# Attention and two feed-forward layers: reordered splits of the first activation block, value sums ahead of a weight block, value loads issued one turn earlier

**Profile.** How to read it: one execution, slowest core, us unless ns; L and a number is a source line. 1 busy time by engine, 2 the same in 40 slices (tenths; PEclk the granted TensorE clock), 3 DMA queues, 4 the chain that set the end, 5 groups by cost and what they waited for, 6 DMA issues and landing times. The chain is left out here.

```text
span 848.5 us, 13133 instructions
## 1 busy us (share of the span) xinstructions
PE 837.1 (99%) x5208; PEld 816.1 (96%) x5208; DVE 543.1 (64%) x598; ACT 497.7 (59%) x701; POOL 311.4 (37%) x292
## 2 busy tenths in 40 slices
PE   7999999999999999999999999999999999999998
PEld 7779999899999999999999999999999999999998
DVE  4867666533233587768656777666677896778642
ACT  4876665554345454444435987887788654535432
POOL 6667686665455600000000485474555500000000
PEclk9999999999999999999999999999999999999999
DMA  8927676564646896454633355576464996645532
GB/s 193 217 71 214 195 249 182 185 212 163 214 150 211 292 388 222 159 217 154 227 115 100 115 182 181 203 229 213 156 206 169 329 402 216 215 171 202 199 118 75
DMA packets 97724, 167.83 MB, mean 198 GB/s; under 512 B 21632, under 2 KB 85632, under 8 KB 93056
## 3 DMA queue, kind: packets, MB, share of 16 engines
q1 hardware_dynamic: 82360, 156.08, 54.1%
q10 hardware_dynamic: 15304, 10.91, 4.7%
HBM read 96.21 MB, written 70.78 MB: 197 GB/s over the span
## 5 line engine op out<-in xcount | busy, mean ns | idle before, releaser
L1298 PE MATMUL ps<-xs,W 128*128 128x384 f32 x2304 | 407.9, 336 | 0.0
L1298 PEld LDWEIGHTS ps<-xs,W 128*128 128x128 f32 x2304 | 398.5, 188 | 4.7 <-issue 3.9
L1316 PE MATMUL ps<-xs,Tm 128*128 128x384 f32 x1968 | 343.9, 334 | 0.2 <-DVE xs L1035 0.2
L1316 PEld LDWEIGHTS ps<-xs,Tm 128*128 128x128 f32 x1968 | 340.7, 188 | 0.5 <-issue 0.5
L783 ACT ACTIVATE xs<-ops 128x768 fp32r<-128x768 f32 (+1 forms) x148 | 111.8, 828 | 161.3 <-PE ps L1316 161.3
L632 POOL TENSOR_TENSOR ops<-ops 128x384 f32<-128x384 f32 x48 | 61.9, 1289 | 318.8 <-DVE ops L1107 255.3
L1035 DVE TENSOR_TENSOR xs<-ops,xs 128x768 fp32r<-128x768 f32 (+1 forms) x148 | 130.3, 942 | 0.0
L1087 DVE SCALAR_TENSOR_TENSOR ops<-ps,t_a 128x768 f32<-128x768 f32 x48 | 45.9, 956 | 99.1 <-ACT t_a L807 98.9
L805 ACT ACTIVATE t_a<-ps 128x768 f32<-128x768 f32 x48 | 39.0, 813 | 94.4 <-PE ps L1298 94.4
L1120 DVE TENSOR_TENSOR X<-ps,X 128x768 f32<-128x768 f32 x41 | 38.7, 956 | 83.5 <-PE ps L1316 83.5
L1102 DVE SCALAR_TENSOR_TENSOR ps<-ps,t_b 128x768 f32<-128x768 f32 x48 | 46.4, 967 | 31.2 <-ACT t_b L830 31.2
(11 more groups left out here) (87 smaller groups left out, 617.8 us busy)
## 6 DMA issues: line engine op xcount, KB each, us to landing
gops<-ops SPq DMA_DIRECT2D x48, 1344.0 KB, 5.8
ops<-gops SPq DMA_DIRECT2D x36, 1536.0 KB, 6.8
X<-gops SPq DMA_DIRECT2D x22, 384.0 KB, 6.5
w_raw<-in_moe_w_in_dram SPq DMA_DIRECT2D x16, 512.0 KB, 5.0
t_raw<-in_moe_w_out_dram SPq DMA_DIRECT2D x6, 1024.0 KB, 11.1
out_dram<-y_out ACTq DMA_DIRECT2D x11, 384.0 KB, 2.6
k_raw<-in_k_dram SPq DMA_DIRECT2D x8, 288.0 KB
q_raw<-in_q_dram SPq DMA_DIRECT2D x16, 144.0 KB, 6.3
```

The source lines that it names most:

```text
L1298: last = mm(banks[:, tb, :], W[:, slot, part, c, f * P:(f + 1) * P], x[:, x_part, at:at + TB], start=c == 0 and s == 0, stop=c == KC - 1 a ...
L1316: last = mm(banks[:, d, :], Tm[:, t, part, j, d * P:(d + 1) * P], g[:, g_part, at * TB:(at + 1) * TB], start=at == 0 and s == 0, stop=at = ...
```

**Timings so far.**

| | before |
|---|---|
| median time of 3 runs | 850.87 us |
| profiled execution, own time | 850.67 us |
| its span | 848.5 us |
| PE busy | 837.1 us (99%) |
| DVE busy | 543.1 us (64%) |
| ACT busy | 497.7 us (59%) |
| POOL busy | 311.4 us (37%) |
| PE busy in 30 to 36 / 36 to 42 / 42 to 48 / 48 to 60 us | 6.00 / 5.52 / 4.43 / 11.58 us |
| PE busy in 80 to 120 / 120 to 160 / 160 to 200 / 200 to 300 us | 40.00 / 39.23 / 39.41 / 100.00 us |

**Task.**

```python
# attention: q, k, v are (4, 8, 576, 64); keys and values are averaged over groups of 8 rows
k_p = k.reshape(B, H, 72, 8, D).mean(axis=3); v_p = v.reshape(B, H, 72, 8, D).mean(axis=3)
scores = (1 / sqrt(D)) * q @ k_p.T
attn = exp(scores - max(scores)); attn = attn / (sum(attn) + 1e-9)
x = (attn @ v_p) as 2304 tokens x 512
# layer 1: h = x @ w_in (512 x 2048); g = h if h >= 1, 0 if h <= -1, else (h + 1)**2 / 4; x = g @ w_out
# layer 2: h = x @ w_in;              g = max(h, 0) + log1p(exp(-abs(h)));               out = g @ w_out
```

**Patch.**

- VectorE: the low part of piece 0 moves from ahead of turn 5 to a place within turn 5, behind the maximum and shift of unit 6.
- ScalarE: the high part of piece 1 moves within turn 6 from the front to behind the copies of the transposed weights, ahead of the exponentials of unit 7.
- GpSimd: the sums of value block 5 move ahead of the low part of the first weight block.
- ScalarE's queue: the load of the values of a unit between the matmuls is issued at the end of the turn that stores the unit before it, not in the next turn.

```diff
+FILL_LO_AT = 5
@@ GpSimd
             pool_values(FIRST - 4)
+            pool_values(FIRST - 3)
             lo_w(0, 0)
-            pool_values(FIRST - 3)
             pool_values(FIRST - 2)
             pool_values(FIRST - 1)
@@ ScalarE, turn(i)
                     copy_qk(i + 2)
-                if i == FILL_HI_AT[1]:
-                    fill_hi_piece(0, 1)
                 if 2 <= i:
                     store_x(i - 2)
@@
                     if i in W_TURN:
                         hi_w(0, W_TURN.index(i))
+                    if i == FILL_HI_AT[1]:
+                        fill_hi_piece(0, 1)
                     for h in range(2):
                         if i <= FIRST - 2:
                             exp_scores(i + 1, h)
@@ ScalarE, shared_turn(t)
                         copy_qk(u)
-                    if old and u - 1 > FIRST:
-                        load_shared_v(u - 1)
@@
                 elif old:
                     store_x(u - 1)
+                    if new and u > FIRST:
+                        load_shared_v(u)
@@ VectorE, turn(i)
                     pair_shift(i + 1)
+                if i == FILL_LO_AT:
+                    fill_lo_piece(0, 0)
                 if old:
@@ VectorE, program
-            for i in range(-1, FIRST - 3):
-                turn(i)
-            fill_lo_piece(0, 0)
-            for i in range(FIRST - 3, FIRST - 1):
+            for i in range(-1, FIRST - 1):
                 turn(i)
             fill_lo_piece(0, 1)
             turn(FIRST - 1)
```

**Predicted.** TensorE was taken to bound the kernel. Waits of 1.4 us at the start and 1.4 us for value loads, 2.8 us in all from 850.87, gave 848.2 us with a little lost again; range 847.3 to 850.2.

**Effect.** Run time stayed within half a per cent, down by 0.41%.

| | before | after |
|---|---|---|
| median time | 851.23 us (6 runs, 850.68 to 852.16) | 847.91 us (6 runs, 847.49 to 848.46) |
| ratio | | 0.9959, 95% interval 0.9949 to 0.9969 |
| profiled execution, own time / span | 850.67 / 848.5 us | 847.62 / 845.8 us |
| PE busy | 837.1 us | 838.0 us |
| PE busy in 36 to 42 / 42 to 48 us | 5.52 / 4.43 us | 6.00 / 5.17 us |

The changed kernel is faster by 0.41% (0.31 to 0.51), about 3.5 us. Where the time came from is read most sharply from starts of TensorE work that are the same in both programs. The span is cut at three of them: the scores of unit 6 (at about 35 us), the last chunk of the first product, `make_h(0, 0, (3,))` (at about 57 us), and the product with the values of the last unit (at about 200 us).

The account below looks back on a forecast made before the run.

Parts of the forecast that it names:

- 2.8 us of waits: Whole span: 1.4 us kept at the start plus 1.4 us from the value loads, taken from 850.87 us.
- TensorE bounds the kernel, so an earlier start of its stream reaches the end undiminished: Whole span: TensorE is busy for 99% of it, so an earlier matmul stream should carry its gain to the end.
- The order of value block 5 and the weight block holds the product of unit 5, 1.2 us: Start: GpSimd summed value block 5 only after the weight block; TensorE's product stood idle 1.19 us, and this wait goes.
- The late shift of unit 6 costs 0.4 us; 1.4 of the 1.6 us are kept: Start: scores come 0.4 us late behind VectorE's split; with 1.2 us for the sums 1.6 us, of which 1.4 kept.
- The deduction of 0.2 us for that block: Start: only 1.4 of 1.6 us kept, since the first weight block's low part still ends at about 43.5 us.
- The high part behind the copies delays the exponentials by under 0.9 us, with slack: Piece 1, unit 7: exponentials held up under 0.9 us, with more than a microsecond of slack until VectorE sums them.
- The value load one turn earlier takes away both waits of TensorE, 1.4 us: Between the matmuls: loads issued over 4 us earlier cover GpSimd's longest wait, 4.3 us; both TensorE waits go, 1.4 us.
- The rival, keys delayed by the earlier value loads: Value loads beside query and key loads and stores: seven units each lose 0.3 us net, about 853 us; slower 0.04.
- The sums fit into the 5.63 us that GpSimd stood idle: Start, GpSimd: value block 5's sums fit the 5.63 us idle before the weight block's high part, so the wait goes.

**Why the prediction was right, and where its steps were off.**

The prediction said 848.2 us, from 2.8 us of waits taken off the 850.87 us then known and a little lost again; the measured time is 847.91 us, the ratio of 0.9959 (0.9949 to 0.9969) stands for a gain of 2.6 to 4.3 us, and the profiles show 3.04 us in the two stretches that the change touches. The main cause is that TensorE no longer stands idle for pooled values that came late, at the start (1.2 us ahead of one product) and between the matmuls (two waits, 1.4 us together); with what hung on them each of the two stretches is 1.52 us shorter. TensorE passes such a gain on whole: the last 649.16 to 649.18 us of the span are the same in eight profiles, whatever happened before them.

**TensorE bounds the kernel, so an earlier start of its stream reaches the end undiminished.** Right: the stretch from the last unit's product to the end was 649.16 us before and after.

**The order of value block 5 and the weight block holds the product of unit 5, 1.2 us.** Right: from the first chunk to this product it was 1.23 us less. With nothing but the sums put back behind the weight block, the kernel took 849.38 us, and the stretch from 35 to 57 us took 22.82 us instead of 21.31, as long as in the kernel before (22.83). The profile before names "issue" as the reason of that wait; the value sum of VectorE that ended right ahead of the product was the better guide.

**The late shift of unit 6 costs 0.4 us; 1.4 of the 1.6 us are kept.** The shift no longer held up the scores, but the 0.4 us were mis-sized: with both splits (low part of piece 0, high part of piece 1) back in their old places and all else changed, the stretch grew by 0.21 us, and the timed ratio was the same, 0.9959. With the sums behind the weight block, the moved splits won nothing at all (22.82 against 22.83 us). Of two waits in a row the later one absorbs what the earlier gives back; the first chunk then waited 0.37 us for the weight block. The deduction of 0.2 us for that block was of the right kind and size: its low part ended 8.76 us after the scores of unit 6 in both kernels. The 1.4 us that were kept came out as 1.52: 0.14 us ahead of the first chunk, 1.23 us ahead of the product, and 0.15 us ahead of the third chunk, which was not in the sum. With only the high part of piece 1 back at the front of its turn the stretch grew by 0.07 us.

**The high part behind the copies delays the exponentials by under 0.9 us, with slack.** Right in its outcome: counted from the scores of unit 6 the exponentials began at 9.81 us, as before (9.82), and VectorE's row sums of unit 7 began at 46.20 us, right after its own previous work, with the exponentials done at about 45.8 us. The slack was smaller than the microsecond that was forecast, 0.4 us, since VectorE reaches these sums earlier too.

**The value load one turn earlier takes away both waits of TensorE, 1.4 us.** Right: 1.52 us in the profile, 0.15 us more than the two waits in it (0.77 and 0.59 us). Made alone, this edit cut the stretch of the units between the matmuls from 141.75 to 140.23 us and the kernel took 849.20 us (ratio 0.9969, 0.9956 to 0.9981); put back alone, the stretch was 141.76 us and the kernel took 849.99 us. The rival, keys delayed by the earlier value loads, did not happen: GpSimd's wait for keys was 4.7 us before and 4.4 us after, and none of it reached TensorE.

**The sums fit into the 5.63 us that GpSimd stood idle.** This step failed as a general statement. They fit when value block 5 has landed, and the row read before showed the length of the hole and not the landing. GpSimd could begin on that block 1.13 us after the scores of unit 6 in the profile after, and between 1.84 and 5.75 us after them in the four other profiles with this order. The idle time left between the sums and the weight block was 3.19 us in the profile after, 1.89 us with the sums moved alone, 0.39 us with both splits in their old places, and none with only the high part in its old place. In the profile of the kernel with only the value load in its old place the block landed so late that the sums held the weight block up: TensorE stood idle for 1.75 us, its granted clock was then 0.67 in one stretch of 2 us and 0.50 in the next, and the stretch from 35 to 57 us took 23.86 us, 1.03 us more than before the change. The change bought its gain with a dependence on that load; over the runs it paid, as the ratio shows. A mean granted clock below 1.000 was no more frequent with this order (5 of 45 executions) than with the old one (14 of 60), but how often the late landing goes wrong, and what delays it, isn't shown.

**What to carry to other kernels.**

On an engine that runs in written order, put short work whose data is there ahead of long work that is still waiting, and read from the rows when that data lands and not only how long the hole is: of a hole of 5.6 us before, between 3.2 us and nothing was left behind 2 us of work. Don't count the waits of a chain twice: where a second wait stands behind the first, removing the first gives only what the second leaves (0.2 us of 0.4 here). Cut two traces at starts of the same work on the bounding engine: the last stretch repeated to 0.02 us in eight profiles and the one before it to 0.02 us in kernels with the same order, where the timed ratios carried 0.1% of uncertainty. But a profile is one execution, and two of them held a meeting or a late landing that changed the first of these stretches by 0.9 and 2.5 us.

**What the runs showed of the hardware.**

- An addition of GpSimd in SBUF and a subtraction of VectorE with both inputs in SBUF didn't run side by side. With the sums moved alone, the subtraction was put on at 37.06 us while GpSimd's addition ran from 36.82 to 38.09 us, and ended at 38.92 us, 1.86 us instead of 0.96: it ended 0.83 us after the addition did. GpSimd's next addition, put on at 38.17 us, waited in its turn: it took 1.33 us instead of 0.73 and ended 0.58 us after the subtraction. In the kernel with the value load moved alone the subtraction took 1.25 us and ended 0.81 us after the addition of 36.44 to 37.72 us. The Trainium skill, SBUF — State Buffer, section "SBUF: two separate sides", says that the port pair shared by the two engines is "an exclusive lock, not a bandwidth split", taken for a whole instruction by whichever starts first, for a VectorE operation with two SBUF inputs against a GpSimd operation that reads SBUF. The traces agree: each end fits a full block and then the operation's own time less some 0.14 us. Which one waits is not always told by the recorded starts: in the profile after, GpSimd's addition was put on at 45.19 us and VectorE's subtraction at 45.33 us, and it was the addition that took 1.68 us instead of 0.73, the subtraction 0.95 us. With a lead of GpSimd of 0.13 to 0.15 us (three meetings in the first 64 us of the eight profiles) VectorE went first, with one of 0.20 us or more it waited. Moving the low part behind the shift took it out of the way of the one meeting that cost time in a profile, 0.90 us with the sums moved alone; how often that meeting comes no run shows.
- In the profile with the value load back, TensorE was busy for 0.83 us in 42 to 44 us and for 1.17 us in 44 to 46 us, with one wait of 1.75 us between; then its granted clock went from 1.00 (2.4 GHz) to 0.67 on average in 46 to 48 us and 0.50 (1.2 GHz) in 48 to 50 us, and eight matmuls of the value product took 1.65 us instead of 1.19. In the kernel before, with 1.64 and 0.98 us in the same two stretches, it stayed at 1.00 (lines below, with the columns stretch, its length, PE busy, granted clock, DMA share, GB/s). A lost wait of TensorE can so cost more than its length: here 1.39 us by the wait and 1.16 us behind it.

```profile
42.00:44.00 2.00, 1.64 (x16) 1.00 0.87 191
44.00:46.00 2.00, 0.98 (x6) 1.00 0.75 217
46.00:48.00 2.00, 1.81 (x13) 1.00 0.25 87
```
